# Overflow slots in one nested guard, and a new order of the last routing steps

**Trace summary.** The page is one execution under the profiler, slowest core; times in us unless marked ns, Lnnn a source line. Parts: engine busy times, 40 slices in busy tenths (PEclk is TensorE's granted clock), DMA queues, the critical chain, the costliest instruction groups (busy, mean ns, idle before and its releaser), DMA issues.

```text
span 1086.4 us, 17274 instructions
## 1 busy us (share of the span) xinstructions
PE 991.5 (91%) x5952; PEld 894.5 (82%) x5952; DVE 476.3 (44%) x1199; ACT 418.2 (38%) x983; POOL 204.4 (19%) x209
## 2 busy tenths in 40 slices
PE   5667678999999999999999998999999999999980
PEld 4566567999899999998998878999999999999970
DVE  3577673232332423324455474454444444544120
ACT  4678774232434334333454323333332323332100
POOL 3445452000200201002002030112111212120210
PEclk8899998999999999999999999999999999999995
DMA  7577867900100100001123165545353636260201
GB/s 161 134 178 178 182 141 269 361 1 1 61 1 1 61 1 31 30 1 60 40 68 130 59 187 143 166 124 156 124 165 109 181 94 195 90 199 27 85 26 30
DMA packets 171842, 115.45 MB, mean 106 GB/s; under 512 B 90111, under 2 KB 147455, under 8 KB 171744
## 3 DMA queue, kind: packets, MB, share of 16 engines
q1 hardware_dynamic: 162864, 86.78, 29.3%
q0 software_dynamic: 8880, 27.43, 7.2%
HBM read 80.39 MB, written 35.75 MB: 107 GB/s over the span
## 4 chain that ended last, share of the span: by engine, by line
PE 81%; DMA 4%; issue 3%; DVE 3%; ACT 2%; POOL 2%; SPq 2%; ACTq 0%; POOLq 0%; DVEq 0%
PE bank L1548 20%; PE bank L1577 19%; PE bank L1456 19%; PE bank L1471 18%; DMA w_raw<-moe_w_in 2%; DMA w_raw<-moe_w_out 2%; PE bank L1492 1%; POOL W L652 1%; PE bank L1378 1%; PE bank L1393 1%; ACT qT L754 1%; PE bank L1485 1%; ACT prob L766 1%; PE bank L1401 1%; DVE prob L965 1%
## 5 line engine op out<-in xcount | busy, mean ns | idle before, releaser
L1577 PE MATMUL bank<-We,hs 128*128 128x512 f32 x960 | 232.2, 392 | 3.1 <-DVE hs L1137 3.1
L1548 PE MATMUL bank<-xe,We 128*128 128x320 f32 (+1 forms) x1440 | 229.4, 314 | 0.0
L1548 PEld LDWEIGHTS bank<-xe,We 128*128 128x128 f32 x1440 | 219.7, 188 | 8.3 <-issue 0.2
L1456 PE MATMUL bank<-xs,W 128*128 128x384 f32 x1152 | 220.2, 340 | 1.7 <-DVE xs L1021 1.7
L1471 PE MATMUL bank<-W,gs 128*128 128x512 f32 x864 | 214.1, 393 | 0.0
L1456 PEld LDWEIGHTS bank<-xs,W 128*128 128x128 f32 x1152 | 203.6, 189 | 6.9 <-issue 1.9
L1577 PEld LDWEIGHTS bank<-We,hs 128*128 128x128 f32 x960 | 177.5, 188 | 37.1 <-issue 3.3
L1471 PEld LDWEIGHTS bank<-W,gs 128*128 128x128 f32 x864 | 160.9, 188 | 29.6
L861 ACT ACTIVATE hs<-bank 128x320 fp32r<-128x320 f32 (+2 forms) x128 | 55.8, 437 | 285.4 <-PE bank L1548 279.8
L1137 DVE SCALAR_TENSOR_TENSOR hs<-bank,hs 128x320 fp32r<-128x320 f32 (+2 forms) x128 | 62.8, 491 | 229.5 <-ACT hs L861 229.5
L1200 DVE TENSOR_TENSOR gate<-bank,gate 128x384 f32<-128x384 f32 x96 | 53.4, 556 | 138.5 <-ACT gate L879 138.3
(11 more groups left out here) (164 smaller groups left out, 837.0 us busy)
## 6 DMA issues: line engine op xcount, KB each, us to landing
raw<-moe_w SPq DMA_DIRECT2D x128, 256.0 KB, 3.0
x_by_expert<-x SPq DMA_DIRECT2D x8, 1320.0 KB, 16.2
xg<-x_by_expert SPq DMA_DIRECT2D x160, 64.0 KB
q_raw<-q SPq DMA_DIRECT2D x32, 144.0 KB, 3.1
k_raw<-k SPq DMA_DIRECT2D x32, 144.0 KB, 4.2
out<-x SPq DMA_DIRECT2D x6, 768.0 KB, 7.3
v_even<-v SPq DMA_DIRECT2D x32, 128.0 KB, 2.6
v_odd<-v SPq DMA_DIRECT2D x32, 128.0 KB, 2.8
```

What stands on the lines that cost most here:

```text
L1456: ins = nc.tensor.matmul(h_ps[c % 2][:, 0:TG], w_in_s[:, wl, c, d], xs[:, xl, d], start=(d == 0 and wl + xl == 0), stop=(d == DC - 1 and x ...
L1548: ins = nc.tensor.matmul(h_bank(k, c, h)[:, 0:w], entry(max(k, 0), c, 0, wl)[:, d * P:(d + 1) * P], x[:, xl, d, h * w:(h + 1) * w], start= ...
L1577: ins = nc.tensor.matmul(ye_ps[SMALL if k == 0 else t][:], h_buf(k, c, hl)[:, t * P:(t + 1) * P], entry(max(k, 0), c, 1, wl), start=(c == ...
```

**Timings so far.**

| what | us |
|---|---|
| median of 3 runs | 1091.34 |
| lowest, highest run | 1090.12, 1092.07 |
| the profiled execution's own time | 1088.1 |
| its span in the trace | 1086.4 |
| TensorE matmuls busy | 991.5 (91% of the span) |
| VectorE busy | 476.3 (44%) |
| ScalarE busy | 418.2 (38%) |
| GpSimd busy | 204.4 (19%) |

**Task.**

```python
h = x @ w_in                                    # 2304 x 512 @ 512 x 2048
x = (h * (1 / (1 + np.exp(-1.702 * h)))) @ w_out
noisy = x @ w_gate + np.log1p(np.exp(x @ w_noise)) * noise
top2 = np.argpartition(-noisy, 2, axis=1)[:, :2]
top2_w = softmax(noisy at top2)                 # per token
for e in range(8):
    for k in range(2):
        mask = top2[:, k] == e
        out[mask] += top2_w[mask, k, None] * (np.maximum(x[mask] @ w1[e], 0) @ w2[e])
```

**Modification.** The seven overflow guards stood one behind the other in the programs of SyncE, GpSimd, ScalarE, VectorE and TensorE. Now the first guard encloses the six others. For the last group, TensorE's ranks come behind the fourth "up" of slot -1 and not behind the fifth; VectorE chooses and assigns ahead of two weight roundings, places ahead of weighing, and sets the main slots' rows ahead of two more roundings; ScalarE takes the second choice's exponential earlier. The roundings of the last four weight blocks of slot 1 go from slot 0 to behind the first hidden block of slot 1.

```diff
 # TensorE; SyncE, GpSimd, ScalarE and VectorE have the same shape
-            for o in range(OVER):
-                with pe.If(over > o + 1):
-                    for c in range(HC):
-                        expert_up(E + o, c)
...
+            def overflow_slot(o):
+                for c in range(HC):
+                    expert_up(E + o, c)
...
+            with pe.If(over > 1):
+                overflow_slot(0)
+                for o in range(1, OVER):
+                    with pe.If(over > o + 1):
+                        overflow_slot(o)
 # TensorE, last group
             expert_up(-1, 3)
+            ranks(last)
             expert_down(-1, 2, range(ET), True)
             expert_up(-1, 4)
-            ranks(last)
 # ScalarE
             soften(NG - 1)
+            second(NG - 1)
             high_of_job(2 * HC)
             high_of_job(2 * HC + 1)
             highs(-1, 3)
-            second(NG - 1)
...
-                if c in (4, 5):
-                    high_of_job(2 * HC + 2 * c + 4)
-                    high_of_job(2 * HC + 2 * c + 5)
             for k in range(1, E):
                 for c in range(HC):
                     highs(k, c)
+                    if k == 1 and c == 0:
+                        for n in range(2 * HC + 12, 4 * HC):
+                            high_of_job(n)
 # VectorE
             soften(NG - 1)
+            choose(NG - 1)
+            assign(NG - 1)
             low_of_job(2 * HC)
             low_of_job(2 * HC + 1)
-            choose(NG - 1)
-            assign(NG - 1)
             lows(-1, 3)
+            place(NG - 1)
             weigh(NG - 1)
+            set_main()
             low_of_job(2 * HC + 2)
             low_of_job(2 * HC + 3)
             lows(-1, 4)
-            place(NG - 1)
-            set_main()
...
-                if c in (4, 5):
-                    low_of_job(2 * HC + 2 * c + 4)
-                    low_of_job(2 * HC + 2 * c + 5)
...
                             for t in range(ST):
                                 finish(k - 1, t)
+                    if k == 1 and c == 0:
+                        for n in range(2 * HC + 12, 4 * HC):
+                            low_of_job(n)
```

More of the change, by code:

```diff
@@ L594, in _ @@
             over = overflow_slots(sp)
-            for o in range(OVER):
[L596 to L606, removed]
+            def overflow_slot(o):
+                k = E + o
+                expert = sp.value_load(over_e[0:1, o:o + 1], min_val=0, max_val=E - 1)
+                row = sp.value_load(over_row[0:1, o:o + 1], min_val=0, max_val=E * CAP - SR)
+                its_w1 = w1[bass.ds(expert, 1)].rearrange("a (k p) (c n) -> (a c) p k n", p=P, n=P)
+                its_w2 = w2[bass.ds(expert, 1)].rearrange("a (c p) n -> (a c) p n", p=P)
+                for n in range(2 * HC * k, 2 * HC * (k + 1)):
+                    load_job(n, (its_w1, its_w2))
+                load_meta(k, row)
+                for t in range(ST):
+                    load_x(tile_no(k, t), row + t * P)
+            with sp.If(over > 1):
+                overflow_slot(0)
+                for o in range(1, OVER):
+                    with sp.If(over > o + 1):
+                        overflow_slot(o)
         @block.gpsimd
@@ L736, in _, with overflow_slot @@
             over = overflow_slots(pool)
[L737 to L744, removed]
+            def overflow_slot(o):
+                k = E + o
+                for t in range(ST):
+                    gather_part(k, t)
+                for t in range(ST):
+                    scatter_y(k, t)
+                pool.wait_ge(y_scattered, tiles_below(k) * 16)
+            with pool.If(over > 1):
+                overflow_slot(0)
+                for o in range(1, OVER):
+                    with pool.If(over > o + 1):
+                        overflow_slot(o)
             pool.wait_ge(y_scattered, tiles_below(E - 1) * 16)
@@ L942, in _, with overflow_slot @@
             over = overflow_slots(act)
[L943 to L949, removed]
-                    for c in range(HC):
-                        highs(k, c)
+            def overflow_slot(o):
+                k = E + o
+                for n in range(2 * HC * k, 2 * HC * (k + 1)):
+                    high_of_job(n)
+                for t in range(ST):
+                    high_of_x(k, t)
+                for c in range(HC):
+                    highs(k, c)
+            with act.If(over > 1):
+                overflow_slot(0)
+                for o in range(1, OVER):
+                    with act.If(over > o + 1):
+                        overflow_slot(o)
         @block.vector
@@ L1349, in _, with overflow_slot @@
             over = overflow_slots(dve)
[L1350 to L1363, removed]
+            def overflow_slot(o):
+                k = E + o
+                expert = dve.value_load(over_e[0:1, o:o + 1], min_val=0, max_val=E - 1)
+                for n in range(2 * HC * k, 2 * HC * (k + 1)):
+                    low_of_job(n)
+                take_meta(k, expert)
+                for t in range(ST):
+                    turn_x(k, t)
+                    low_of_tile(k, t)
+                for c in range(HC):
+                    lows(k, c)
+                for t in range(ST):
+                    finish(k, t)
+            with dve.If(over > 1):
+                overflow_slot(0)
+                for o in range(1, OVER):
+                    with dve.If(over > o + 1):
+                        overflow_slot(o)
         @block.tensor
@@ L1630, in _, with overflow_slot @@
             over = overflow_slots(pe)
-            for o in range(OVER):
-                with pe.If(over > o + 1):
-                    for c in range(HC):
-                        expert_up(E + o, c)
-                        if c:
-                            expert_down(E + o, c - 1, range(ST), True)
-                    expert_down(E + o, HC - 1, range(ST), True)
+            def overflow_slot(o):
+                for c in range(HC):
+                    expert_up(E + o, c)
+                    if c:
+                        expert_down(E + o, c - 1, range(ST), True)
+                expert_down(E + o, HC - 1, range(ST), True)
+            with pe.If(over > 1):
+                overflow_slot(0)
+                for o in range(1, OVER):
+                    with pe.If(over > o + 1):
+                        overflow_slot(o)
 NAMES = ["q", "k", "v", "moe_w_in", "moe_w_out", "moe2_w_gate", "moe2_w_noise", "moe2_noise", "moe2_w1", "moe2_w2"]
```

**After the run.** Faster: a run takes 1.2% less time than it did.

The changed kernel takes 1077.09 us (median of 4 runs, 1075.49 to 1079.60), the kernel before 1090.73 us beside it (4 runs, 1088.81 to 1092.07): a ratio of 0.9878, 95% interval 0.9853 to 0.9904, or 13.6 us less. The prediction was 1070.8 us with a range of 1066.5 to 1077.0; the time lies 0.1 us above the range, and the gain is two thirds of the 20.5 us forecast.

What follows compares the result with a forecast made beforehand. TensorE was taken to bound the kernel through the dense and expert stages, but not its end, where skipped guards were. From 1091.3, 20 us for the tail and 0.5 for the reordering gave 1070.8 us, range 1066.5 to 1077.0.

Steps and rivals of the forecast that it cites:

- the separate bursts of instruction fetches, 5 us apart: After the scatters, near 1067 to 1087 us: each burst read as one skipped guard's code fetch, about 4.95 us.
- The step that failed: Program end after nesting: GpSimd ends at 1065.5 after one skipped guard; with about one us for leaving, span about 1066.5.
- TensorE's own term: Program end after nesting: one skipped guard left, so TensorE ends near 1060.3, its last expert matmuls over at 1055.3.
- the whole idle tail: The 26 us to 1086.4 with no engine busy, read as skipped guards; nesting was to take 20 us off.
- The reordering: Routing steps before the first full slot: 0 to 2 us gained, 0.5 in the sum.
- The reason given: Before the first full slot: earlier placing leaves untouched the chain from hidden-unit split (627.54) to first row load (634.89).
- the load it named: The first full slot's first row load, leaving at 634.89, directly behind a weight load at 634.45.
- The feared cost of the four later roundings: Roundings ahead of the full slot's later splits hold TensorE up 2.6 us; with tail whole, 1093.9 us; slower: 0.03.

**Why the prediction was half right.**

- The main cause of the measured gain is the nesting, in TensorE's program. Before, TensorE skipped seven guards one after the other, 3.6 us and then 4.7 to 5.3 us each, from 1052.0 to 1086.1 us in the trace, and it was the last engine at the end. The first of the seven ended within 0.3 us of the last matmul and was hidden behind it; the other six made the tail. With the nested guards alone the kernel took 1076.89 us, against 1091.60 before; the changed kernel took 1077.09.
- That the separate bursts of instruction fetches, 5 us apart, were one skipped guard each: right. The guards' records start and end with them, and the 16 KB instruction packets in the last 33 us fell from 13 to 2. Of whose they were the prediction was unsure, TensorE's or GpSimd's. They were TensorE's: it reaches its first guard at 1052.0, 3.3 us ahead of the end of its own last matmul, so its sequencer runs ahead of its matmuls, and GpSimd goes through all seven of its guards within 3.8 us.
- The step that failed: the prediction had it that "GpSimd, at 1060.5 + 4.95 = 1065.5, sets the end, with about one us for leaving the program", that is, one skipped guard behind its last scatter. The engine was the right one, the terms were not. GpSimd pays no 4.95 us for its guard, whose record is 0.05 us long; it waits for its scatters until 1063.1, and then it drains for 9.145 us before it can meet the others. That puts the end at 1063.2 + 9.1 + 0.2 = 1072.5 us in the time of the trace before, and not at 1066.5: 6.0 us of the 6.3 us by which the prediction was too low. With that term the sum would have been 1091.3 - 13.9 - 0.5 = 1076.9 us. TensorE's own term was too high as well, without harm: its one remaining guard was to end 5 us after the last matmul, and in the changed kernel TensorE leaves 0.2 us after it (1060.5 and 1060.7).
- The mistake behind it was to take the whole idle tail for one cause. In the trace before, the drain (1063.2 to 1072.3) lies under TensorE's guards (1052.0 to 1086.1); it cost nothing, and it is neither in the busy times nor in the chain of waits. It stands in the trace all the same, among the instructions of the line that leaves the program.
- That the end is the later of two paths and not their sum was shown with four guards left on TensorE and everything else as before: TensorE is then done 3.6 us before GpSimd's drain ends, and that kernel took 1079.16 us, a ratio of 0.9873 to the kernel before, where the changed one has 0.9878. In its trace the scatters landed 2.3 us later after their issue than in the changed kernel's, beside instruction fetches; whether skipped guards can cost something by that way stays open. And with the last wait for the scatters moved from GpSimd to SyncE, GpSimd's drain began 2.6 us before that wait ended, and the tail behind the last matmul fell from 17.4 to 14.5 us.
- The reordering was to give 0 to 2 us, with 0.5 in the sum. Alone it took 1089.97 us against 1091.60, a ratio of 0.9994 (0.9966 to 1.0021): the median is within the forecast, and not to be told from nothing. The reason given holds in the traces, though the load it named is the small slot's and not the first full slot's: that load stands in the queue behind a weight load that waits for VectorE's overflow arithmetic, and from the hidden-unit split to it, it is 7.35 us before and 7.22 after. The feared cost of the four later roundings, 2.6 us, lies just outside the interval, which ends at 2.3 us more.
- The Trainium skill, page "Advanced Engine Details and Errata", section "Control Flow Timing", gives about 108 ns for a compare-and-branch. The 0.04 to 0.06 us records on GpSimd and SyncE are about half of it; TensorE's skipped guards, at 3.4 to 5.6 us, are far from it. The Trainium skill, the same page, section "ISA Cache", gives cache lines of 16 KB; the trace before agrees for the queue of the bursts, with 13 instruction packets of 0.21 MB in its last 33 us, 16 KB each, while a second instruction queue moved 8 packets of 0.07 MB, about 8 KB each.
- A TensorE slot is the longest to jump over (by the source 312 matmuls and as many weight loads, against ten indirect DMAs on GpSimd). That may be why its guards are the dear ones, but the price against the length jumped was not tried.

**What to carry to other kernels.**

Guards over code that seldom runs are not free when they are skipped: where they stand one behind the other at the end of an engine's program, nest them, so that the usual case jumps once. Before an idle tail is put down to one cause, list the end of every engine (branches, drains, last waits), and take the gain as the distance to the second latest engine, not as the whole of what the latest one sheds. If GpSimd has issued indirect DMAs and its drain comes last, another engine can make the last wait, and the drain then runs beside the landing.

**What the hardware showed that was not expected.**

- GpSimd's drain at the end of the program took 9145 ns in the traces of five kernels, to the nanosecond, and 9309 ns where it began before the scatters had landed; the other engines' drains took 8 to 80 ns. The Trainium skill, page "VectorE: DVE Perf Modes", section "The DRAIN you can't avoid", speaks of drains of about 12 ns on all five engines, which the runtime puts ahead of a program and behind it. SyncE's 13 ns is near it once, GpSimd's 9145 ns is not, and for the end of this program the measurement decides; as the trace lists these drains under a line of the kernel, they may be others than the page means. Whether the indirect DMAs make it so long was not tried.
- A skipped guard on TensorE took 4.7 to 5.6 us where its matmuls were over, with 16 KB packets of instruction fetch beside it. The first one, of 3.4 to 3.8 us, began while the last matmuls ran and ended within 0.4 us of their end in all six traces, so that a single guard there let TensorE leave its program within half a us of its last matmul.
- Runs of one kernel differ by up to 1% (1085.2 to 1095.3 us for the kernel before). Part of that lies ahead of everything the change touches: the dense block ends between 598.0 and 601.9 us in the six traces, and TensorE's granted clock share over the first 195 us is 0.91 in the trace before and 0.88 in the trace after. Another part lies around the small slot. In the trace after, TensorE waited 1.6 us until 645.9 and 1.75 us until 664.4, and about each of these waits a stretch ran at the lower of its two levels (1.2 and not 2.4 GHz; granted share 0.86 over 640 to 650 us and 0.71 over 660 to 670). Over 640 to 680 us the granted share lay between 0.87 and 0.96 from trace to trace, with either order of the code at 0.87, so a difference of 2 us is read from medians or from a stage's own rows, not from two single runs.
